# Three of seven products on GpSimd without its sum, four on VectorE with one sum of two

### What does this kernel compute?

```python
batch, seq, d_model, kernel_size, n_heads = 4, 3584, 192, 7, 8
w = np.exp(weight_gen - np.max(weight_gen, axis=-1, keepdims=True))
w = w / (np.sum(w, axis=-1, keepdims=True) + 1e-09)
x_pad = np.concatenate([np.zeros((B, K - 1, D)), x], axis=1)
x_unf = x_pad[:, np.arange(S)[:, None] + np.arange(K)[None, :], :]   # 7 shifted views
out = np.einsum('bshk,bskhg->bshg', w, x_unf.reshape(B, S, K, H, 24))
x = out.reshape(14336, 192)
logits = x @ phi                        # 32 slots; softmax over tokens and over slots
slot_input = softmax(logits, 0).T @ x   # then two expert matmuls a slot
x = softmax(logits, 1) @ slot_out
# then: argmax expert of each token, relu(x @ w1[e]) @ w2[e], scaled
```

### What was edited?

GpSimd makes products 4, 5 and 6 and no sum. VectorE makes products 0 to 3 and adds product 1 to product 0 in place, between the chunk's maximum and product 2. Every product has a buffer of its own. TensorE adds six terms a chunk as before, now all in the chunk's own step: product 4, the sum, product 5, product 2, product 6, product 3. In the last chunk, where TensorE took all seven products, it now takes six terms too.

```diff
-KV = 5
+KV = 4
-        prod, r2 = at("prod", r1, [P, KV + 3, JD])
+        prod, r2 = at("prod", r1, [P, KV + 4, JD])
@@ sync
-            sp.wait_ge(term, KV * (C - 1) + K - 1)
+            sp.wait_ge(term, 5 * C)
@@ gpsimd
-            def pool_product(c, par, k, dst):
+            def pool_product(c, par, k):
                 if k == KV:
                     pool.wait_ge(x_in[par], 8 * (c - par) + 16)
                     if isinstance(c, int) and c == 0:
+                        pool.wait_ge(halo_set, 2)
                         pool.wait_ge(halo_z, nb - 2)
                     pool.wait_ge(w_two, c + 1)
-                    wait_for(pool, x_ps, NB * (c - 1))
-                else:
-                    wait_for(pool, pool_add, c)
+                wait_for(pool, term, 5 * (c - 1) + 2 * (k - KV) + 1)
...
             def sums(c, par, last):
-                pool_product(c, par, KV, KV + par)
+                pool_product(c, par, KV)
                 if not last:
                     w_shift(c + 1, 1 - par)
-                pool_product(c, par, KV + 1, KV + 2)
-                if last:
-                    return
-                pool.wait_ge(pool_tap, c + 1)
-                pool.wait_ge(pool_last, c + 1)
-                nc.gpsimd.tensor_tensor(prod[:, KV + par, :], prod[:, KV + par, :], prod[:, KV + 2, :], ALU.add).then_inc(pool_add, 1)
+                pool_product(c, par, KV + 1)
+                pool_product(c, par, KV + 2)
@@ tensor
             def step(c, par):
-                if live(c - 1) and not drain(c):
-                    pool_term(c - 1, 1 - par)
                 if live(c - 2):
                     slot_sums(c - 2, par)
                 if live(c - 1):
                     logits(c - 1)
                 if live(c):
-                    tap_term(c, 0)
-                    tap_term(c, 1)
+                    pool_term(c, KV)
                 if live(c - 1):
                     back(c - 1, 0)
                     back(c - 1, 1)
                 if live(c):
-                    tap_term(c, 2)
+                    sum_term(c)
+                    pool_term(c, KV + 1)
                 if live(c - 1):
                     back(c - 1, 2)
                     back(c - 1, 3)
                 if live(c - 1):
                     logit_rows(c - 1)
                 if live(c):
+                    tap_term(c, 2)
+                    pool_term(c, KV + 2)
                     tap_term(c, 3)
-                    if final(c):
-                        pool_products(c, par)
-                    tap_term(c, 4)
@@ vector
-                wait_for(dve, term, KV * (c - 1) + k + 1)
+                if k < 2:
+                    wait_for(dve, term, 5 * (c - 1) + 2)
+                elif k == 2:
+                    wait_for(dve, term, 5 * (c - 1) + 4)
+                else:
+                    wait_for(dve, x_ps, NB * c)
...
+            def add_taps(c):
+                dve.wait_ge(tap, 3 * c + 2)
+                nc.vector.tensor_tensor(prod[:, 0, :], prod[:, 0, :], prod[:, 1, :], ALU.add).then_inc(tap_add, 1)
@@ vector, step
                     chunk_max(c - 1)
                     new_max(c - 1, 1 - par)
                 if live(c):
-                    product(c, par, 2)
+                    add_taps(c)
                 if live(c - 2) and not drain(c):
                     gather(c - 2, par)
                 if live(c + 1):
                     w_sums(c + 1, 1 - par)
                 if live(c):
-                    product(c, par, 3)
+                    product(c, par, 2)
                 if live(c + 1):
                     w_recip(c + 1)
                 if live(c):
-                    product(c, par, 4)
+                    product(c, par, 3)
```

More of the change, by code:

```diff
@@ L204, in mixed_experts @@
         w_max, w_sub, w_ex, w_sum, w_rec, w_norm = (sem(n) for n in ("w_max", "w_sub", "w_ex", "w_sum", "w_rec", "w_norm"))
-        tap, last_tap = sem("tap"), sem("last_tap")
-        pool_tap, pool_last, pool_add = sem("pool_tap"), sem("pool_last"), sem("pool_add")
+        tap, last_tap, tap_add = sem("tap"), sem("last_tap"), sem("tap_add")
+        pool_tap, pool_last = sem("pool_tap"), sem("pool_last")
         term = sem("term")
@@ L395, in pool_product @@
                     if isinstance(c, int) and c == 0:
+                        pool.wait_ge(halo_set, 2)
                         pool.wait_ge(halo_z, nb - 2)
                     pool.wait_ge(w_two, c + 1)
-                    wait_for(pool, x_ps, NB * (c - 1))
-                else:
-                    wait_for(pool, pool_add, c)
+                wait_for(pool, term, 5 * (c - 1) + 2 * (k - KV) + 1)
                 xs = x_raw[:, par, k * D:k * D + JD].rearrange("p (a g) -> p a g", g=G)
                 ws = w_pool[:, par, :, k - KV:k - KV + 1].broadcast_to([P, J * H, G])
-                nc.gpsimd.tensor_tensor(prod[:, dst, :].rearrange("p (a g) -> p a g", g=G), xs, ws, ALU.mult).then_inc(pool_tap if k == KV else pool_last, 1)
+                nc.gpsimd.tensor_tensor(prod[:, k, :].rearrange("p (a g) -> p a g", g=G), xs, ws,
+                                        ALU.mult).then_inc(pool_tap if k < K - 1 else pool_last, 1)
             def sums(c, par, last):
-                pool_product(c, par, KV, KV + par)
+                pool_product(c, par, KV)
                 if not last:
                     w_shift(c + 1, 1 - par)
-                pool_product(c, par, KV + 1, KV + 2)
-                if last:
-                    return
-                pool.wait_ge(pool_tap, c + 1)
-                pool.wait_ge(pool_last, c + 1)
-                nc.gpsimd.tensor_tensor(prod[:, KV + par, :], prod[:, KV + par, :], prod[:, KV + 2, :], ALU.add).then_inc(pool_add, 1)
+                pool_product(c, par, KV + 1)
+                pool_product(c, par, KV + 2)
             sums(0, 0, False)
@@ L677, in add_term, with pool_term, sum_term @@
                     mm.then_inc(term, 1)
+            def pool_term(c, k):
+                if k < K - 1:
+                    pe.wait_ge(pool_tap, 2 * c + k - KV + 1)
+                else:
+                    pe.wait_ge(pool_last, c + 1)
+                add_term(c, k, k == KV, False)
+            def sum_term(c):
+                pe.wait_ge(tap_add, c + 1)
+                add_term(c, 0, False, False)
             def tap_term(c, k):
                 if k < KV - 1:
-                    pe.wait_ge(tap, (KV - 1) * c + k + 1)
+                    pe.wait_ge(tap, 3 * c + k + 1)
                 else:
                     pe.wait_ge(last_tap, c + 1)
[L684 to L694, removed]
+                add_term(c, k, False, k == KV - 1)
             def back(c, i):
```

### Where does the old version spend its time?

How to read it: one execution, slowest core, us unless ns; L and a number is a source line. 1 busy time by engine, 2 the same in 40 slices (tenths; PEclk the granted TensorE clock), 3 DMA queues, 4 the chain that set the end, 5 groups by cost and what they waited for, 6 DMA issues and landing times.

```text
span 572.7 us, 13032 instructions
## 1 busy us (share of the span) xinstructions
PE 539.9 (94%) x4232; PEld 493.6 (86%) x4232; DVE 441.8 (77%) x927; ACT 290.4 (51%) x674; POOL 169.2 (30%) x104
## 2 busy tenths in 40 slices
PE   1999999999999889999999999999999999999995
PEld 1888888888888537699999999999999999999994
DVE  6789999989998671477777777777777777777775
ACT  2143443443443543455655566555665556555662
POOL 5958877888873033200000000000000000000000
PEclk9999999999999979999999999999999999999999
DMA  7469545566320720300010001000010000100010
GB/s 244 155 185 268 176 168 178 209 221 218 122 97 2 164 59 12 99 29 29 29 55 27 27 27 48 35 27 27 27 55 27 27 27 27 55 27 27 27 52 34
DMA packets 20521, 48.04 MB, mean 84 GB/s; under 512 B 2064, under 2 KB 13072, under 8 KB 18831
## 3 DMA queue, kind: packets, MB, share of 16 engines
q1 hardware_dynamic: 20494, 47.71, 25.2%
HBM read 36.69 MB, written 11.01 MB: 83 GB/s over the span
## 4 chain that ended last, share of the span: by engine, by line
PE 74%; DVE 11%; issue 7%; DMA 4%; ACT 3%; POOL 0%; DVEq 0%; SPq 0%; ACTq 0%; POOLq 0%
PE bank L893 29%; PE bank L895 14%; PE bank L882 10%; PE bank L671 8%; DVE prod L992 5%; DMA sw1b<-in_moe_w 3%; PE bank L713 3%; PE bank L855 2%; PE bank L873 2%; PE bank L720 2%; DVE bank L966 1%; ACT xcT L490 1%; DVE bank L970 1%; PE bank L739 1%; PE bank L807 1%
## 5 line engine op out<-in xcount | busy, mean ns | idle before, releaser
L893 PE MATMUL bank<-w2s,h_hi 128*128 128x384 f32 x896 | 266.1, 353 | 0.0
L895 PE MATMUL bank<-w2s,h_lo 128*128 128x192 f32 x896 | 224.3, 250 | 0.0
L1251 DVE SCALAR_TENSOR_TENSOR h_lo<-bank,h_hi 128x512 fp32r<-128x512 f32 x224 | 154.9, 692 | 49.7 <-ACT h_hi L620 44.4
L620 ACT ACTIVATE h_hi<-bank 128x512 fp32r<-128x512 f32 x224 | 135.0, 603 | 98.4 <-PE bank L882 95.1
L895 PEld LDWEIGHTS bank<-w2s,h_lo 128*128 128x128 f32 x896 | 170.4, 190 | 9.2
L893 PEld LDWEIGHTS bank<-w2s,h_hi 128*128 128x128 f32 x896 | 168.9, 189 | 0.1
L671 PE MATMUL bank<-ident,prod 128*128 128x128 f32 x1020 | 121.2, 274 | 4.9 <-DVE prod L992 4.8
L671 PEld LDWEIGHTS bank<-ident,prod 128*128 128x128 f32 x1020 | 111.9, 141 | 13.1 <-DVE prod L992 8.5
L992 DVE TENSOR_TENSOR prod<-x_raw,bank 128x1536 f32<-128x1536 f32 x70 | 121.0, 1746 | 0.3 <-DVE x_raw L1125 0.2
L426 POOL COPY c_tok<-c_hl 128x512 f32 (+1 forms) x28 | 17.1, 614 | 269.4 <-PE bank L855 266.1
L882 PE MATMUL bank<-cT,gs 128*128 128x512 f32 x224 | 94.6, 423 | 0.1
(11 more groups left out here) (132 smaller groups left out, 445.3 us busy)
## 6 DMA issues: line engine op xcount, KB each, us to landing
x_raw<-in_x SPq DMA_DIRECT2D x13, 1344.0 KB, 5.7
out<-y_all SPq DMA_DIRECT2D x28, 384.0 KB, 2.3
sw<-in_moe_w SPq DMA_DIRECT2D x8, 768.0 KB, 7.5
w_raw<-in_weight_gen SPq DMA_DIRECT2D x14, 224.0 KB, 7.4
sw1a<-in_moe_w SPq DMA_DIRECT2D x4, 768.0 KB, 10.7
sw1b<-in_moe_w SPq DMA_DIRECT2D x1, 3072.0 KB, 17.0
x_raw<-in_x SPq DMA_DIRECT2D x1, 768.0 KB, 6.9
w1e<-in_moe_w SPq DMA_DIRECT2D x2, 384.0 KB, 4.2
```

Source lines behind the costliest of these rows:

```text
L620: nc.scalar.activation(h_hi[:, fc % 4, :], p_h[fc % 2][:, :], ACT.Relu).then_inc(hi_sb, 1)
L893: nc.tensor.matmul(p_y[s][:, 0:2 * D], h_hi[:, fc % 4, s * P:(s + 1) * P], w2s[:, fc, :], start=(fc == 0), stop=False)
L895: mm = nc.tensor.matmul(p_y[s][:, D:2 * D], h_lo[:, fc % 4, s * P:(s + 1) * P], w2s[:, fc, 0:D], start=False, stop=(fc == FC - 1))
L1251: nc.vector.scalar_tensor_tensor(h_lo[:, fc % 4, :], p_h[fc % 2][:, :], 0.0, h_hi[:, fc % 4, :].bitcast(F32), ALU.max, ALU.subtract).then_ ...
```

### How long did it take before?

| | before |
|---|---|
| median of 3 runs | 574.28 us |
| profiled execution | 574.55 us, span 572.7 us |
| PE (TensorE matmul) busy | 539.9 us, 94% |
| DVE (VectorE) busy | 441.8 us, 77% |
| ACT (ScalarE) busy | 290.4 us, 51% |
| POOL (GpSimd) busy | 169.2 us, 30% |
| products on DVE, L992 | 70, 1746 ns each |
| products on POOL, L403 | 28, 2831 ns each |
| sums on POOL, L414 | 13, 3475 ns each |
| transposes of the terms, L671 | 1020, 121.2 us busy |
| load of `sw1b` after the last chunk | 3072 KB, 17.0 us |

### What did the forecast say?

TensorE (11.83 of 12.35 us a chunk) and VectorE (11.46) were taken as close to the bound, with the sum waiting for GpSimd. About 12 chunks give +14 us, the last chunk -1, the start about even: 588 us, range 578 to 601.

### Did it help?

Change in run time: +3.4%.

The kernel after takes 593.94 us (median of 4 runs, 591.8 to 594.58) against 574.49 us before: 1.034 times as long, 95% interval 1.0305 to 1.0373. It is slower by 19.5 us.

A forecast was written before the change was run, and what follows sets the result against it.

The forecast's parts named there:

- The main cause: In the loop, VectorE's sum of two SBUF operands is shut out by GpSimd's product and waits 2 us.
- Who gets in first at the end of GpSimd's product: In the loop, GpSimd's third product might precede VectorE's waiting sum: another 2.83 us a chunk, about 620 us, chance 15%.
- The logits come 12 transposes sooner, so the 0.77 us wait goes: In the loop, one term instead of two follows the last product, saving 1.42 us and ending VectorE's 0.77 us wait.
- The price of a chunk: In the loop, the 0.77 us wait is won but the sum starts late: 1.2 us net lost a chunk.
- The ends: Outside the loop's 12 chunks: start about even, last chunk loses one term of 12 transposes, -1 us.
- The way to the other side: The loop's sum doesn't wait; a chunk falls to TensorE's 11.83 us, time about 568 us; chance of faster 0.12.

### Why was the prediction right, and where its sum was off?

The forecast was 588 us, slower; measured were 593.94 us, slower and inside the range. The main cause is the one it named. VectorE's new sum reads both operands from SBUF, and such an operation and a GpSimd operation that reads SBUF shut each other out. With the sum replaced by an operation of the same width in the same place that has one operand in PSUM the kernel took 576.9 us: 17 of the 19.5 us lost. With one operand of a product moved from PSUM to SBUF in the kernel before, nothing else changed, it took 586.8 us instead of 574.2. The sum lasted 1.76 us where no GpSimd product ran beside it, and 2.4 to 4.3 us in the kernel after, where it ended about 1.6 us behind GpSimd's product. By the Trainium skill (SBUF — State Buffer, Summary: rules for kernel authors) the one that is issued second is blocked until the first is done. The traces agree, by the numbers just given.

**Who gets in first at the end of GpSimd's product** was left open: the forecast gave 15% to GpSimd's third product getting in ahead of the waiting sum. In the traces it is VectorE: two GpSimd products in a row took 7.2 instead of 5.7 us with the sum between them.

**"The logits come 12 transposes sooner, so the 0.77 us wait goes"** was wrong as a step. The wait grew to 1.09 us. The forecast counted only the terms behind the last product and did not ask what TensorE could begin with: the sum is TensorE's second term and comes late, and 70 transposes (7.9 us) stand behind it until the next logits. With TensorE taking the sum later, 48 transposes behind it, the wait went. The sum was asked for a microsecond later than forecast and so waited about 1.0 us for GpSimd and not 2.0.

**The price of a chunk was nearly right in spite of it**, 1.2 us forecast and 1.1 us measured (13.44 against 12.35 us), and that was in part luck: two errors, the wait for the logits that didn't go and the later, shorter wait in the sum, cancel. They cancel because the price is set by a ring of waits (a closed round, in which each step waits for the one before and the last releases the first of the next chunk) in which the logits have no part, and which the forecast didn't name: GpSimd's weights, its first product, the shift (a subtraction of 0.98 us for the weights of the next chunk), its second product (ends 6.9 us behind the weights), the sum (1.6 us more), and VectorE's work to the next weights (5.0 us). With TensorE taking the sum later the wait for the logits went, the sum was stretched to 3.75 us, and a chunk still took 13.44 us. Whatever VectorE gains ahead of the sum it waits for in the sum.

**The ends were off, and that is the 6 us.** The forecast's sum had the start even and the last chunk 1 us shorter. Ahead of the first maximum 0.7 us were lost; the first two chunks behind it took 15.6 and 14.2 us instead of 13.4, 3 us in all; and the last chunk took 3.6 us more than before and not 1 us less. Together that is 8.3 us over the forecast; apart from it the twelve chunks took 0.6 us less than the 14 us forecast, and 0.8 us came back behind the stage. In the first two the place of the sum does cost: with TensorE taking the sum later they took 13.1 and 13.3 us. In the last chunk GpSimd has no shift to do between its products, so the sum, asked for at 195.58 us, fell just behind the start of the third product and lasted 4.31 us. The chain of waits of the kernel after at that place:

```profile
195.58 4.31 DVE prod L995
...
199.93 4.32 PE bank L667 x24
```

The 24 transposes behind it took 4.32 us where they take 2.84 in the loop: TensorE had idled for 3.24 us, and the granted clock from 199.93 to 202.00 us was 0.50.

**The way to the other side was real, but not for the reason given.** The forecast put it at 568 us, if the sum did not wait. It can be had: with a sum of the same width, also of two operands in SBUF (products 2 and 3), made behind VectorE's last product, where GpSimd has just finished its three, and taken last by TensorE, the sum took 1.76 us and the kernel 564.1 us, 1.6% faster than before. Leaving the sum's place alone and only taking the clash away gave 576.9 us, because the ring through the 70 transposes then held the loop (12.6 us a chunk). So the change as built had two faults, the clash and the place, and in the loop the first hid the second: with the place alone mended on TensorE's side the kernel took 585.9 us and a chunk no less, with both mended (the sum's stand-in with an operand in PSUM) 569.9 us.

What the change could gain can be had without the new split of the products: the kernel before with TensorE's order alone altered, GpSimd's sum ahead of the last product, took 567.3 us, and 564.1 us with six terms in the last chunk too. There the step that the forecast counted on, fewer transposes behind the last product, does end the wait for the logits. TensorE's 11.6 us a chunk (the forecast had 11.83) is the bound of both versions.

### What carries over to other kernels?

Before work is moved between VectorE and GpSimd, look where each operand lives. In this kernel a VectorE operation with two SBUF operands waited for the GpSimd operation under way (2.4 to 4.3 us instead of 1.76) and then held up the next; it helped to give it a PSUM operand (576.9 instead of 593.9 us) or to put it where GpSimd rests (564.1 us). When a late result feeds an engine that works in order, count all the work queued behind it up to the next value that closes the loop, not only what follows the last input. And a loop may have several rings of waits of nearly the same length (here 13.4, 12.6 and 12.2 us); shortening one that isn't the longest leaves a chunk as long as it was, even if the profile's chain of waits runs through it, for a wait inside an operation looks like work there.

### What was unexpected in the hardware?

The lower clock of TensorE showed at two places in the kernel after. It had idled for 1.97 us ahead of 34.78 us and for 3.24 us ahead of 199.93 us. The windows there (the number before the DMA share is the granted clock):

```profile
34.78:36.60 1.82, 1.81 (x13) 1.82 (x14) 1.82 (x2) 0.00 (x0) 0.00 (x0) 0.77 0.34 76
36.60:39.28 2.68, 2.68 (x15) 2.68 (x14) 2.68 (x4) 0.00 (x0) 0.00 (x0) 0.52 0.00 0
...
50.67:53.51 2.84, 2.84 (x26) 2.84 (x27) 2.84 (x4) 0.00 (x0) 0.00 (x0) 1.00 0.13 36
...
199.93:202.00 2.07, 2.07 (x10) 2.07 (x11) 2.07 (x3) 0.00 (x0) 0.00 (x0) 0.50 0.00 0
...
144.53:147.37 2.84, 2.84 (x26) 2.84 (x27) 2.84 (x4) 0.00 (x0) 2.68 (x1) 1.00 0.00 0
```

0.50 is the lower of its two levels, 1.2 GHz; the 24 transposes there took 4.50 and 4.32 us. The idle time of 1.61 us ahead of 144.53 us, which comes in every chunk of the loop, left the clock at 1.00. But the length of the idle time alone doesn't decide it: after 2.22 us ahead of 50.67 us the clock was 1.00 and the 24 transposes took 2.84 us, as in the loop. What else does is left open.
